# Preparing q and k one to two steps sooner, moving stores and weight loads in the queue, and choosing experts ahead

### What is the reference?

```python
scores = scale * np.matmul(q, k.transpose(0, 1, 3, 2))
scores = np.where(causal, -1000000000.0, scores + cum[:, :, :, None] - cum[:, :, None, :])
attn = softmax(scores)
x = np.matmul(attn, v)                        # (B*S, H*D) rows
expert_idx = np.argmax(xn @ en.T / tau, axis=1)
out[mask] = gate_w[mask, None] * (np.maximum(x[mask] @ w1[e], 0.0) @ w2[e])   # for each expert e
h = np.maximum(np.maximum(x @ w1, x @ w2), x @ w3)
return h @ w_out
```

### What does the change do?

The high part of q is written at steps 2 and 5 of the pair before (3 and 6 before), k's copy and q's low part at steps 2 and 6 (k at 3 and 6, q at 4 and 7 before). `finish` of the second head moves from step 2 to 3. SyncE issues stores of x and weight loads in the middle of a pair, behind its loads of q and k, one weight piece in each of four pairs, where two pieces ahead of each of two pairs' loads stood. GpSimd splits the first weights in halves between two heads of the last five pairs. The logits are summed before and within the last pair, and the first half of the blocks chooses its expert in its last step; the second half does so right after the last logits, ahead of the last rows of x.

```diff
+            def later_work(n):
+
+                if n < 3:
+                    sp.wait_ge(x_done, NP)
+                    store_blocks(sp, 3 * n, 3 * n + 3, 0, DM)
+                if n == 4:
+                    sp.wait_ge(x_done, NP + 2 * n)
+                    for m in range(3):
+                        store_blocks(sp, BS + 3 * m, BS + 3 * m + 3, 0, DM // 2)
+                if n == 6:
+                    sp.wait_ge(x_done, NP + 2 * n)
+                    store_blocks(sp, BS, 2 * BS, DM // 2, DM * 3 // 4)
+                if 1 <= n <= d.QW:
+                    load_expert(sp, d, 0, 0, n - 1)
+
+            def pair(i, r, qk=True, vT=True, between=None):
 
                 sp.wait_ge(scores_done, i * STEPS + (T + 1))
                 load_cum(sp, i * 2 + 2, 0)
@@ -373,6 +389,8 @@
                 load_v(sp, i * 2 + 2, 0)
                 if qk:
                     next_qk(i + 2, 1)
+                if between is not None:
+                    later_work(between)
                 sp.wait_ge(pv_done, i * STEPS + STEPS)
                 load_v(sp, i * 2 + 3, 1)
 
@@ -385,22 +403,9 @@
                     pair(i * 2 + r, r)
             half = NP // 2
             for i in range(half, NP - 1):
-                if i < half + 3:
-                    sp.wait_ge(x_done, NP)
-                    store_blocks(sp, 3 * (i - half), 3 * (i - half) + 3, 0, DM)
-                if i == half + 4:
-                    sp.wait_ge(x_done, 2 * (half + 4))
-                    for n in range(3):
-                        store_blocks(sp, BS + 3 * n, BS + 3 * n + 3, 0, DM // 2)
-                if i == half + 6:
-                    sp.wait_ge(x_done, 2 * (half + 6))
-                    store_blocks(sp, BS, 2 * BS, DM // 2, DM * 3 // 4)
-                if i >= half + 5:
-                    for n in range(2):
-                        load_expert(sp, d, 0, 0, 2 * (i - half - 5) + n)
-                pair(i, i % 2, qk=i + 2 < NP, vT=i + 3 < NP)
+                pair(i, i % 2, qk=i + 2 < NP, vT=i + 3 < NP, between=i - half)
             for q in range(d.QW):
-                sp.wait_ge(first_split, q + 1)
+                sp.wait_ge(first_split, 2 * q + 2)
...
+            def split_half(n):
+
+                high, low = expert_piece(d, 0, 0, n // 2)
+                at = slice(n % 2 * (d.PW // 2), (n % 2 + 1) * (d.PW // 2))
+                pool.wait_ge(d.raw_loaded[n // 2], 16)
+                nc.gpsimd.tensor_copy(high[:, at], d.raw[:, n // 2, at]).then_inc(first_high, 1)
+                pool.wait_ge(first_high, n + 1)
+                nc.gpsimd.tensor_tensor(low[:, at], d.raw[:, n // 2, at], high[:, at].bitcast(F32), ALU.subtract
+                                        ).then_inc(first_split, 1)
+
+            def pair(i, half=None):
 
                 for p in range(2):
                     pool.wait_ge(q_ready, i * 2 + (p + 1))
                     split_k(i * 2 + p, p)
                     copy_q(i * 2 + p, p)
+                    if p == 0 and half is not None:
+                        split_half(half)
+                for p in range(2):
                     ven_copy(i, p)
 
...
-            with pool.Fori(2, NP) as i:
+            with pool.Fori(2, NP - 5) as i:
                 pair(i)
-
-            for q in range(d.QW):
-                high, low = expert_piece(d, 0, 0, q)
-                pool.wait_ge(d.raw_loaded[q], 16)
-                nc.gpsimd.tensor_copy(high, d.raw[:, q, :]).then_inc(first_high, 1)
-                pool.wait_ge(first_high, q + 1)
-                nc.gpsimd.tensor_tensor(low, d.raw[:, q, :], high.bitcast(F32), ALU.subtract).then_inc(first_split, 1)
-            pool.wait_ge(first_split, d.QW)
+            for i in range(NP - 5, NP):
+                pair(i, i - (NP - 5))
+            for n in range(5, 2 * d.QW):
+                split_half(n)
+            pool.wait_ge(first_split, 2 * d.QW)
...
+            def finish_logits(i):
+
+                s, h = i // HB, i % HB
+                dve.wait_ge(pv_done, i * STEPS + STEPS)
+                scale_sums(i, 1, FULL + 2)
...
+            def finish_x(i):
+                s, h = i // HB, i % HB
...
+                if p == 1:
+                    finish_logits(i)
+                    finish_x(i)
+                    return
...
-                    if n == 2 and not first:
-                        finish(i - 1, 1)
                     if n == T + 1 and not last:
                         keep_ven(i + 1, turn_bank(r, n))
-                    if n in (3, 6) and not last:
+                    if n in (2, 6) and not last:
                         k_high(i + 1, n // 6)
-                    if n in (4, 7) and not last:
-                        q_low(i + 1, n // 7)
+                        q_low(i + 1, n // 6)
+                    if n == 3 and not first:
+                        finish(i - 1, 1)
                     if n == 6:
                         finish(i, 0)
+                    if n == 5 and last:
+                        dve.wait_ge(x_done, NH - 2)
+                        sum_logits(nc, d, BS, 2 * BS, HB - 1).then_inc(logits_summed, 1)
+                        dve.wait_ge(logits_summed, 2)
+                    if n == STEPS - 1 and last:
+                        first_greatest(nc, d, dve, 0, BS, route_chain[0])
 
...
-            k_high(0, 1)
-            q_low(0, 1)
...
+            k_high(0, 1)
+            q_low(0, 1)
             row_min(0, 0, 1)
...
+            dve.wait_ge(x_done, NP)
+            sum_logits(nc, d, 0, BS, HB).then_inc(logits_summed, 1)
+            dve.wait_ge(weight_ready, 1)
             pair(NP - 1, 1, last=True)
-            dve.wait_ge(x_done, NP)
-            sum_logits(nc, d, 0, BS, HB)
-            dve.wait_ge(x_done, NH - 2)
-            sum_logits(nc, d, BS, 2 * BS, HB - 1).then_inc(route_chain, 1)
-            finish(NP - 1, 1)
-            dve.wait_ge(x_done, NH)
-            dve.wait_ge(weight_ready, 1)
-            first_greatest(nc, d, dve, route_chain)
+            finish_logits(NP - 1).then_inc(parts_done, 1)
+            dve.wait_ge(parts_done, 1)
+            nc.vector.tensor_tensor(d.logits[:, BS:2 * BS, :], d.logits[:, BS:2 * BS, :], d.parts[:, BS:2 * BS, HB - 1, :],
+                                    ALU.add).then_inc(logits_summed, 1)
+            dve.wait_ge(logits_summed, 3)
+            first_greatest(nc, d, dve, BS, 2 * BS, route_chain[1])
+            finish_x(NP - 1)
...
+                    if n in (2, 5) and not last:
+                        split_q(i + 1, n // 5)
                     if n in by_act:
                         copy(i, r, n)
-                    if n in (3, 6) and not last:
-                        split_q(i + 1, n // 6)
-                    if n == T + 1 and squares:
+                    if n == STEPS - 2 and squares:
                         act.wait_ge(x_done, NP)
                         square(i - NP // 2, i - (NP // 2 - 1))
...
-def first_greatest(nc, d, dve, chain):
-
...
+    logits, rank, top, first = d.logits[:, low:high, :], d.rank[:, low:high, :], d.top[:, low:high], d.first[:, low:high]
+    nc.vector.tensor_reduce(top, logits, AX.X, ALU.max).then_inc(chain, 1)
...
-            pe.wait_ge(d.onehot_ready, 1)
+            pe.wait_ge(d.onehot_ready, 2)
```

More of the change, by code:

```diff
@@ L235, in attention @@
     first_high, first_split = sem("first_high"), sem("first_split")
-    squared, weight_ready, route_chain = d.squared, sem("weight_ready"), sem("route_chain")
+    squared, weight_ready, route_chain = d.squared, sem("weight_ready"), [sem(f"route_chain{i}") for i in range(2)]
+    parts_done, logits_summed = sem("parts_done"), sem("logits_summed")
     with ExitStack() as ctx:
@@ L360, in next_vT @@
                 load_vT(sp, i, slot)
-            def pair(i, r, qk=True, vT=True):
+            def later_work(n):
[12 more added lines that the diff above has]
+            def pair(i, r, qk=True, vT=True, between=None):
                 sp.wait_ge(scores_done, i * STEPS + (T + 1))
@@ L440, in ven_copy @@
                 nc.gpsimd.tensor_copy(v_sb[:, p, :, D:D + E], ven[:, :, p, :]).then_inc(ven_copied, 1)
-            def pair(i):
+            def split_half(n):
[7 more added lines that the diff above has]
+            def pair(i, half=None):
                 for p in range(2):
@@ L542, in scale_sums @@
                 dve.wait_ge(sums, i * 4 + (2 * p + 2))
+            def finish_logits(i):
+                s, h = i // HB, i % HB
+                dve.wait_ge(pv_done, i * STEPS + STEPS)
+                scale_sums(i, 1, FULL + 2)
+                o = slots(psO[:, 1, 0:(FULL + 2) * W])
+                for a in range(2):
+                    rows = slice(a * TAIL, (a + 1) * TAIL)
+                    nc.vector.tensor_scalar(d.parts[rows, ds(s * BS + 2 * FULL, 1), ds(h, 1), :
+                                                    ].rearrange("p a b e -> p (a b e)"), o[rows, a, D:D + E],
+                                            rsum[rows, 1, a:a + 1], None, ALU.mult)
```

(43 more changed lines are left out.)

### What does the profiler show before the change?

How to read it: one execution, slowest core, us unless ns; L and a number is a source line. 1 busy time by engine, 2 the same in 40 slices (tenths; PEclk the granted TensorE clock), 3 DMA queues, 4 the chain that set the end, 5 groups by cost and what they waited for, 6 DMA issues and landing times.

```text
span 922.2 us, 16604 instructions
## 1 busy us (share of the span) xinstructions
PE 850.1 (92%) x4964; PEld 769.1 (83%) x4965; DVE 426.5 (46%) x924; ACT 350.9 (38%) x678; POOL 265.0 (29%) x261
## 2 busy tenths in 40 slices
PE   3989898989763999999999999989999999999997
PEld 3988888888762788888888888779999999999996
DVE  6667676766579672652888300035231221212120
ACT  3655555655464434334444343324221211211111
POOL 3322323232163564554555533421010010000000
PEclk9999999999995999999999999999999999999999
DMA  7553546556534653634666410135001010000001
GB/s 181 145 146 95 136 99 168 168 132 176 141 94 160 218 170 119 212 113 138 219 209 216 128 45 34 46 93 169 24 25 34 23 35 35 1 36 1 35 1 35
DMA packets 53126, 98.15 MB, mean 106 GB/s; under 512 B 23705, under 2 KB 27161, under 8 KB 53089
## 3 DMA queue, kind: packets, MB, share of 16 engines
q1 hardware_dynamic: 46048, 79.83, 29.7%
q0 software_dynamic: 3440, 11.27, 4.2%
q10 hardware_dynamic: 3600, 6.56, 1.9%
HBM read 79.67 MB, written 17.97 MB: 106 GB/s over the span
## 4 chain that ended last, share of the span: by engine, by line
PE 69%; DVE 3%; DMA 1%; issue 1%; ACT 1%; SPq 0%; ACTq 0%; DVEq 0%
PE m_psH L1369 15%; PE m_psY L1369 15%; PE o_psU L1617 8%; PE o_psU L1619 8%; PE o_psU L1618 8%; PE o_psD L1617 3%; PE o_psD L1618 3%; PE o_psD L1619 3%; PE m_psT L1396 2%; PE m_psX L1359 1%; DMA kl<-cum_dram 1%; PE o_psX L1610 1%; PE psO L822 1%; PE psO L827 1%; DVE row_hot L1058 0%
## 5 line engine op out<-in xcount | busy, mean ns | idle before, releaser
L1369 PE MATMUL m_psH<-wexp,m_x_high 128*128 x400 | 103.8, 402 | 1.0 <-ACT m_x_high L1306 1.0
L1369 PE MATMUL m_psY<-wexp,m_h_high 128*128 x400 | 97.9, 397 | 1.2 <-ACT m_h_high L1317 1.2
L1617 PE MATMUL o_psU<-x_high,wb_high 128*128 128x384 f32 x288 | 97.5, 339 | 0.0
L1619 PE MATMUL o_psU<-x_high,wb_low 128*128 128x384 f32 x288 | 96.3, 334 | 0.0
L1618 PE MATMUL o_psU<-x_low,wb_high 128*128 128x384 f32 x288 | 96.2, 334 | 0.0
L1265 POOL TENSOR_TENSOR m_h_low<-hT,m_h_high 128x512 fp32r<-128x512 f32 x48 | 75.3, 1591 | 71.6 <-ACT hT L1318 71.6
L917 DVE TENSOR_TENSOR wexp<-raw,wexp 128x1024 fp32r<-128x1024 f32 x60 | 93.7, 1565 | 1.9
L1369 PEld LDWEIGHTS m_psH<-wexp,m_x_high 128*128 128x128 f32 x400 | 74.3, 191 | 16.7 <-issue 1.6
L1208 DVE CAST wexp<-raw 128x1024 fp32r<-128x1024 f32 x56 | 53.8, 961 | 71.6 <-PE m_psY L1369 70.9
L1369 PEld LDWEIGHTS m_psY<-wexp,m_h_high 128*128 128x128 f32 x400 | 73.4, 188 | 16.1 <-issue 1.4
L679 ACT ACTIVATE prob<-negs,rowmin 128x128 f32<-128x128 f32 (+2 forms) x144 | 82.0, 579 | 11.9 <-DVE rowmin L533 11.9
(11 more groups left out here) (190 smaller groups left out, 1773.5 us busy)
## 6 DMA issues: line engine op xcount, KB each, us to landing
raw<-in_w SPq DMA_DIRECT2D x64, 512.0 KB, 4.8
qk_raw<-in_qk SPq DMA_DIRECT2D x64, 288.0 KB, 4.2
ys_dram<-y ACTq DMA_DIRECT2D x25, 256.0 KB, 2.0
vT_sb<-in_vT SPq DMA_DIRECT2D x16, 288.0 KB, 4.4
raw<-in_wf SPq DMA_DIRECT2D x6, 768.0 KB, 4.2
v_sb<-in_v SPq DMA_DIRECT2D x32, 128.0 KB, 2.6
out_rows_dram<-out_rows SPq DMA_DIRECT2D x16, 256.0 KB, 2.0
x_dram<-xall SPq DMA_DIRECT2D x3, 768.0 KB, 3.7
```

The costliest lines, as they stand in the source:

```text
L1369: return nc.tensor.matmul(out, rows[:, c, :], cols, start=start, stop=stop)
L1617: nc.tensor.matmul(out, ah, bh, start=(c == 0), stop=False)
L1619: last = nc.tensor.matmul(out, al, bh, start=False, stop=(c == len(pairs) - 1))
```

### How fast was the old version?

| | us |
|---|---|
| time, median of 3 runs | 926.04 (924.84 to 927.17) |
| the profiled execution's time | 924.07 |
| its span | 922.2 |
| TensorE busy, whole span | 850.1 (92%) |
| TensorE busy from 40 to 80 us (attention) | 36.92 of 40 |
| TensorE busy from 260 to 300 us (end of attention, routing) | 18.81 of 40 |
| TensorE busy from 300 to 480 us (experts) | 179.74 of 180 |

### What happened to the run time?

The edit saved 3.9% of the run time.

The changed kernel takes 890.48 us (median of 4 runs, 887.92 to 892.33) where the kernel before takes 926.61 us (924.84 to 927.74): the ratio is 0.961, with a 95% interval of 0.958 to 0.9639, or 36.1 us saved. The prediction had 905.5 us, with 897 to 915 as its range: the direction was right, and the gain was about 1.8 times the one forecast (36.1 against 20.5 us).

A forecast was written before the change was run, and what follows sets the result against it. The prediction took TensorE to set the pace in attention. Gains of 12 (copy of q), 5 (queue) and 4.5 us (end of attention), less 1 us, make 20.5 us: 926 becomes 905.5 us, range 897 to 915.

The forecast's parts named there:

- The copy of q: Ahead of the tail's scores in attention: 13 TensorE waits for GpSimd's copy of q, 14.9 us in all, 12 us counted as gained.
- the low part starts late: GpSimd's chain to the copy of q: q's low part, computed a step sooner, should start it some 2 to 3 us earlier.
- The row minima: Bunched VectorE work in steps 2, 3 and 6 makes new waits; at worst 0.8 us more per pair, about 934 us (slower: 0.04).
- The queue: Waits for decay rows on three pairs, taken to be behind stores or weight loads: 5 of 5.7 us counted as gained.
- The end of attention: From the logits' sums to the first routing product: 8.15 us should fall to about 3.5, gaining 4.5; last pair may lose 1.
- the comparison: At the end of attention: a comparison of 2.15 us should be short, as GpSimd's splits beside it are partly over.
- The 2.09 us of sums: At the end of attention: the logits' sums, 2.09 us, move into the last pair, part of the 4.5 us gain.
- The start: One wait for decay rows at the start, 12.1 of 17.8 us, which the change was said to leave alone.

### Why was the prediction too careful?

The main cause of the gain: VectorE, ScalarE and GpSimd prepared q and k so late that TensorE stopped twice in every pair of heads, ahead of the first head's scores and ahead of the tail's scores at step T, which need the second head's q. The change takes both stops away; a pair falls from some 15.4 us to 13.21 us. The gain is kept in full only because stores no longer stand ahead of the loads of decay rows in the queue; TensorE needs these rows, too, for a head's scores. The four combinations of preparation (q and k sooner, `finish` a step later) and queue (stores and weight loads in the middle of a pair, GpSimd's splits in halves) show it:

| | queue as before | queue moved |
|---|---|---|
| preparation as before | 927.2 us | 920.2 us |
| preparation sooner | 908.6 us | 890.1 us |

The preparation is worth 18.6 us with the old queue and 30.2 us with the new one. Start and routing add nothing that was measured: the whole change takes 890.48 us.

**The copy of q, forecast at 12 us: the step that failed.** The prediction took the 14.9 us of listed waits for GpSimd's copy of q, 1.15 us a pair, and cut it to 12. The mechanism was right, and the size was wrong: the pairs gave some 30 us, 24.07 us up to pair 12 and, at 2.2 us a pair, some 6.5 us in the last three. Two things were missing. First, a listed wait is shorter than the stop, as in this pair of the kernel before (timeline of TensorE):

```profile
125.89 0.79 PE L827 MATMUL psO<-v_sb,pT 128*128 128x73 f32 x6
...
127.85 0.40 PE L774 MATMUL psS<-kh,qs 128*128 128x288 f32 x1 [1.17 <-POOL qa L432]
```

At step T 1.17 us are listed, but from the start of the product before to that of the scores 1.96 us pass, and 0.59 us in the kernel after, without the stop: it costs 1.37 us. The end of a matrix product in the trace is modelled, so some of the stop hides in the duration of the product before it; the Trainium skill says the same in "Perfetto Trace Analysis", section "Tensor Engine Instruction (MATMUL, LD_WEIGHTS)", that the profiler estimates this end, and the 0.2 us here agree. Second, and this the prediction put at nothing, the other head had a stop of its own, which the waits list under the row minima or under nothing, with 0.19 to 0.46 us at a time. With only the second head prepared sooner a pair took about 14.0 us, with only the first head 14.6 us: 1.4 and 0.8 us, which make up the 2.2 us.

**What made q late.** The prediction said that the low part starts late. It did, since VectorE takes its work in the program's order: the second head's low part stood behind VectorE's copy of step 7, which waits for transposes by TensorE, the engine that then waited for q. One step sooner, ahead of that copy, the wait is gone (14.9 us of waits before, none with that head alone moved). That VectorE's `finish`, the scaling of the pair before, held the first head was only half of it: with `finish` alone put behind, VectorE waited 1.17 us for ScalarE's high part of q, and the pairs at full clock stayed at 15.35 to 15.86 us.

**The row minima, feared as a cost.** The prediction took 2.9 us off for row minima that would come later. They cost nothing: from pair 1 to pair 12 no pair of the changed kernel is over 13.23 us, and TensorE's waits there list none for them.

**The queue, forecast at 5 us.** The prediction counted the waits for decay rows behind stores and weight loads, 5.7 us, as nearly all gained. They fell to 2.0 us, and the last three pairs, which lost 7.0 us over the others before, still lose 5.4 us, in one pair of 18.58 us: in place, the term brought about 1.7 us. The queue alone gained 7.0 us in the kernel's time, some 2.2 us of it at the end of attention. Together with the preparation it is worth 18.5 us, which the prediction did not count: with the old queue a store waits for `finish`, and the preparation moves `finish` from step 2 to step 3. With the preparation alone that store was issued 6.02 us behind the tail's scores, in the kernel before 4.27 us, and the wait for the decay rows behind it grew as much, from 3.47 to 5.24 us; all these waits grew from 5.7 to 11.5 us. Shorter pairs are not the reason: with the second head alone prepared sooner, pairs of 14.0 us and `finish` left at step 2, the waits took 5.9 us; with `finish` alone moved to step 4, in pairs as long as before, 16.9 us. The preparation of both heads with `finish` left at step 2 was not run. A hole of that kind also brings the granted clock down: with the preparation alone the last long pair took 21.58 us at a mean clock of 0.76, 8.4 us over the others, with 5.2 us as the longest wait for decay rows.

**The end of attention, forecast at 4.5 less 1 us.** It gave 2.0 us, from the last tail scores to the first expert product: 33.48 us before, 31.44 us after. With preparation and queue alone it is 31.24 us, with the queue alone 31.29 us, with the preparation alone 33.39 us, so the choice ahead is not what gave it. What did is the queue's part of the change: GpSimd's splitting now ends sooner. The timeline of the kernel before shows the comparison under it:

```profile
271.98 2.35 POOL L486 TENSOR_TENSOR wexp<-raw,wexp 128x1024 fp32r<-128x1024 f32 x1
...
272.36 2.14 DVE L904 TENSOR_TENSOR rank<-logits,top 128x144 f32<-128x144 f32 x1
```

The same comparison with preparation and queue moved and the routing as before, in the timeline of VectorE:

```profile
238.51 0.31 DVE L917 TENSOR_TENSOR rank<-logits,top 128x144 f32<-128x144 f32 x1
```

It takes 0.31 us with the same shape when no GpSimd instruction runs beside it, as the prediction expected. The Trainium skill, "SBUF — State Buffer", section "Who interferes with whom", says that a VectorE instruction with two SBUF inputs contends with a GpSimd instruction that reads SBUF; the 2.14 us, which end just behind GpSimd's 2.35, agree. The 2.09 us of sums, which the prediction counted as gained, gave nothing: before, they ran beside TensorE's last 18 products with v, for which VectorE has to wait anyway. With the sums gone it stands idle there (timeline of VectorE, kernel after):

```profile
236.07 0.16 DVE L553 TENSOR_SCALAR rsum<-psO 128x6 f32<-128x6 f32 x1 [0.97 <-PE psO L868]
```

Choosing ahead then brought the routing's first product another 0.5 us closer to the last tail scores (15.19 against 15.70 us), and the last rows of x, now in VectorE's way behind it, took that back: from that product to the first expert product 16.25 us pass, against 15.54 us.

**The start, which the prediction let out.** The first tail scores come 1.84 us sooner, but against preparation and queue alone only 0.58 us of that is left at the last pair.

### What carries over to other kernels?

Size a repeated stop by the distance between starts of neighbouring instructions, with and without it, and ask of every small wait which of its conditions ended last in fact: here more than a third of the prize (0.8 of 2.2 us a pair) stood under a wrong name or none. When a piece of work moves, ask who else waits for it: a store at the head of a queue waited for `finish`, and with `finish` one step later every load behind the store came 1.7 us later, and much of the difference between the 25.6 us that the two parts gained one by one and their 37.1 us together lies there. And put what another engine waits for ahead, in each engine's program, of anything that itself waits for that engine.

### What did the runs show of the hardware?

TensorE's clock fell behind quite short stops. With the first head alone prepared sooner it idled 1.28 us before the tail scores at 64.94, and these scores started 0.24 us apart (0.13 to 0.14 us elsewhere); TensorE stayed slow for some 7 us, at a granted clock of 0.81 over the pair, so that the pair took 3.3 us more. Most pairs with a stop of nearly that length kept the clock, the next one with 1.27 us among them. With `finish` moved alone seven of fifteen pairs had a granted clock of 0.77 to 0.90; three of these also waited 3.7 to 7.3 us for decay rows, the other four only for the copy of q (1.38 to 1.54 us at step T). A kernel that just keeps its clock can thus lose more by a small change than the change itself costs.

The profiled execution of the changed kernel (892.33 us, the slowest of its four) also gave back 4.4 us behind the first expert product (635.4 us from there to the end, 631.0 us before). Some 2.5 us of it are in the first products of the output network, which started 0.32 us apart (0.18 us before). Its windows view around that place (length, busy us and instructions of TensorE, its weight loads, VectorE, ScalarE and GpSimd, granted clock, DMA share, GB/s):

```profile
554.00:584.00 30.00, 25.64 (x119) 22.43 (x118) 4.08 (x7) 6.63 (x12) 10.16 (x11) 0.89 0.33 97
```

The kernel before has the same gap there and a clock of 1.00. Nothing in the change acts on this place; why the clock fell in this execution was not tried.
